# Later routings' digits: a 128x128 matmul replaced by VectorE block transposes and copies

## The edit

For the later routings, the step `digit` on TensorE is gone. After each count, VectorE gathers the counts into 32 partitions, adds them up, flags the reached levels, turns the 32 flags by a 32x32 block transpose so that every partition has them all, adds them, adds the digit before, copies the result to the other three groups of 32 partitions, and goes on to the next comparison. The counts move to slots 0, 3, 6, 9, 11, 13. The first routing keeps its matmuls. Four steps are reordered: `begin(1)` comes before the first pass's `xl`, and two `lo_m` go from there into that pass; ScalarE copies the last unit's rows ahead of the logits; GpSimd forms the first `prod` ahead of waiting for `npow`; and the state products write 48 rows and not 64, with the gap set to zero once.

```diff
+PLAN_LATER = {0: ("count", 0), 3: ("count", 1), 6: ("count", 2), 9: ("count", 3), 11: ("count", 4), 13: ("count", 5),
+              17: ("rows", 0), 19: ("before", 0), 23: ("tiles", 0)}
...
+            for b in (4, 6):
+                v.memset(bank[:, b, 0:NP * D], 0.0).then_inc(s_gapk, 1)
...
+                tp, halves = P // m, m // 32
+                for q in range(tp):
+                    for half in range(halves):
+                        row = q * m + half * 32
+                        inner.inc(v.tensor_copy(count4[:, half, :, q],
+                                                bank[row:row + 32, R, C_COUNT + q * E:C_COUNT + (q + 1) * E]))
+                dve.wait_ge(s_dve, order.at)
+                inner.step(v.tensor_reduce(total[:, 0:halves], count4[:, 0:halves, :, 0:tp], AX.X, ALU.add))
+                inner.step(v.tensor_tensor(reach2[:, 0:halves], total[:, 0:halves],
+                                           needc[0:32].unsqueeze(1).broadcast_to([32, halves, E]), ALU.is_ge))
+                inner.step(v.tensor_reduce(found[:, 0:halves], reach2[:, 0:halves], AX.X, ALU.max))
+                inner.step(v.transpose(turned_[:, 0:halves].rearrange("p a b -> p (a b)"),
+                                       found[:, 0:halves].unsqueeze(2).broadcast_to([32, halves, 32])))
+                inner.step(v.tensor_reduce(many_[:], turned_[:, 0:halves].rearrange("p a b -> p (a b)"), AX.X, ALU.add))
+                if w == 0:
+                    inner.step(v.tensor_scalar(digit[0:32], many_[:], float(1 << DIGITS[w][0]), None, ALU.mult))
                 else:
...
+                    inner.step(v.scalar_tensor_tensor(out=digit[0:32], in0=many_[:], scalar=float(1 << DIGITS[w][0]),
+                                                      in1=digit[0:32], op0=ALU.mult, op1=ALU.add))
+                for q in range(1, P // 32):
+                    inner.inc(v.tensor_copy(digit[q * 32:(q + 1) * 32], digit[0:32]))
+                dve.wait_ge(s_dve, order.at)
+                after_digit(inner, n)
...
-            lo_m(9)
-            lo_m(10)
+            begin(1)
...
-                    if first and f == 2:
-                        lo_m(11)
+                    if first and 2 <= f < 5:
+                        lo_m(7 + f)
...
-            begin(1)
-            expert(0, PLAN, first=True)
+            expert(0, PLAN_LATER, first=True)
...
+                if n == NU + 1:
+                    rows(n - 2, (n - 2) % 4)
                 if n >= 3:
                     logits(n - 3)
-                if 2 <= n < NU + 2:
+                if 2 <= n < NU + 1:
                     rows(n - 2, (n - 2) % 4)
...
+            bonus(0)
             pool.wait_ge(s_npow, 2)
...
-                    mm = pe.matmul(bank[64 * par:64 * par + 64, where, n * D:(n + 1) * D], flat[:, h * D:h * D + 64],
+                    mm = pe.matmul(bank[64 * par:64 * par + D, where, n * D:(n + 1) * D], kv[q][:, 0, h, :],
```

More of the change, by code:

```diff
@@ L52 @@
 PASSES = 2 * len(DIGITS)
-CNT_PHASE = 2 * PASSES + 3
+CNT_FIRST = 2 * PASSES + 3
+CNT_LATER = PASSES + 3
 PLAN = {0: ("count", 0), 1: ("digit", 0), 2: ("count", 1), 3: ("digit", 1), 5: ("count", 2), 6: ("digit", 2),
@@ L156, in build @@
         reach = sb("reach", [64, E])
-        count4 = sb("count4", [64, E, TP])
-        total = sb("total", [64, E])
+        reach2 = sb("reach2", [32, 2, E])
+        total = sb("total", [32, 2, E])
+        found = sb("found", [32, 2])
+        many_ = sb("many", [32, 1])
+        digit = sb("digit", [P, 1])
+        scratch_ = place[0]
         list4 = sb("list4", [LR, 2 * LT, TP])
+        count4 = at("count4", [32, 2, E, TP], F32, scratch_)
+        turned_ = at("turned", [32, 2, 32], F32, scratch_)
         lists = sb("lists", [LR, 2 * LT])
@@ L385, in _, with normal @@
             g.memset(ones[:], 1.0).then_inc(s_set, 1)
-            def products(u):
+            def normal(u):
                 q = u % Q
@@ L390, in products, with bonus @@
                 g.tensor_tensor(kv[q][:, 0], kv[q][:, 0], npow[:], ALU.mult).then_inc(s_knsc, 1)
+            def bonus(u):
+                q = u % Q
                 pool.wait_ge(s_scaled, u + 1)
@@ L405, in _ @@
                 if n < NU:
-                    products(n)
+                    normal(n)
+                if 1 <= n < NU:
+                    bonus(n)
                 if n >= 1:
@@ L596, in build @@
         FIRST_MARK, ROUTE_MARK, LAST_MARK = {}, {}, {}
-        FIRST_OPS, ROUTE_OPS, BEGIN_OPS = 67, 87, 8
+        FIRST_OPS, ROUTE_OPS, BEGIN_OPS = 67, 87 + 6 * 6 + 2 * 2, 8
         def thresholds(m):
@@ L736, in digit_of @@
             def digit_of(inner):
-                return bank[:, FIRST_DIGIT if inner.marks is FIRST_MARK else R, C_DIGIT:C_DIGIT + 1]
+                if inner.marks is FIRST_MARK:
+                    return bank[:, FIRST_DIGIT, C_DIGIT:C_DIGIT + 1]
+                return digit[:]
             def compare(inner, n):
@@ L768, in after_count @@
                 if inner.marks is FIRST_MARK:
-                    got = bank[0:m, R, C_COUNT:C_COUNT + E]
-                else:
[L771 to L781, removed]
+                    inner.step(v.tensor_tensor(reach[0:m, :], bank[0:m, R, C_COUNT:C_COUNT + E], needc[0:m, :],
+                                               ALU.is_ge))
+                    with nc.allow_low_precision("0 or 1 is exact"):
+                        inner.inc(v.tensor_reduce(flag[w][0:m, :], reach[0:m, :], AX.X, ALU.max))
@@ new lines, in after_count @@
+                    inner.mark(("flag", n))
+                    return
+                tp, halves = P // m, m // 32
[6 more added lines that the diff above has]
+                inner.step(v.tensor_reduce(total[:, 0:halves], count4[:, 0:halves, :, 0:tp], AX.X, ALU.add))
@@ L882, in after @@
             def after(inner, ph, what, n):
-                place_ = {"count": 2 * n + 1, "digit": 2 * n + 2, "rows": 2 * PASSES + 1,
-                          "before": 2 * PASSES + 2, "tiles": 2 * PASSES + 3}[what]
+                if inner.marks is FIRST_MARK:
+                    place_ = {"count": 2 * n + 1, "digit": 2 * n + 2, "rows": 2 * PASSES + 1,
+                              "before": 2 * PASSES + 2, "tiles": 2 * PASSES + 3}[what]
+                else:
+                    place_ = {"count": n + 1, "rows": PASSES + 1, "before": PASSES + 2, "tiles": PASSES + 3}[what]
+                    place_ += CNT_FIRST - CNT_LATER
                 if inner.marks is LAST_MARK:
-                    place_ -= 2 * PASSES + 1
-                dve.wait_ge(s_cnt, ph * CNT_PHASE + place_)
+                    place_ -= PASSES + 1
+                dve.wait_ge(s_cnt, ph * CNT_LATER + place_)
                 if what == "count":
@@ L928, in expert @@
                 if more:
-                    inner = resume(e + 1, ROUTE_MARK if plan is PLAN else LAST_MARK)
+                    inner = resume(e + 1, ROUTE_MARK if plan is PLAN_LATER else LAST_MARK)
                     if plan is PLAN_LAST:
@@ L978, in expert @@
                         turned(e + 1, k)
-                    if plan is PLAN:
+                    if plan is PLAN_LATER:
                         begin(e + 2)
@@ L998, in _ @@
                 turned(0, k)
-            begin(1)
-            expert(0, PLAN, first=True)
+            expert(0, PLAN_LATER, first=True)
             with dve.Fori(1, E - 2) as e:
-                expert(e, PLAN)
+                expert(e, PLAN_LATER)
             expert(E - 2, PLAN_LAST)
@@ L1056, in grow @@
                 where = 4 + 2 * (b % 2)
-                flat = kv[q][:].rearrange("p two h d -> p (two h d)")
                 for h in range(H):
                     n, par = h // 2, h % 2
-                    mm = pe.matmul(bank[64 * par:64 * par + 64, where, n * D:(n + 1) * D], flat[:, h * D:h * D + 64],
+                    mm = pe.matmul(bank[64 * par:64 * par + D, where, n * D:(n + 1) * D], kv[q][:, 0, h, :],
                                    kv[q][:, 1, h, :], start=True, stop=True, skip_group_check=True)
@@ L1192, in routing @@
                     if s_ in plan:
-                        sums(e + 1, *plan[s_], marks=ROUTE_MARK if plan is PLAN else LAST_MARK)
+                        sums(e + 1, *plan[s_], marks=ROUTE_MARK if plan is PLAN_LATER else LAST_MARK)
                 def bank_free(g):
@@ L1282, in _ @@
             keep_warm(12, 0)
-            expert(0, PLAN)
+            expert(0, PLAN_LATER)
             with pe.Fori(1, E - 2) as e:
-                expert(e, PLAN)
+                expert(e, PLAN_LATER)
             expert(E - 2, PLAN_LAST)
```

## The program it belongs to

```python
for t in range(S):                                   # recurrence, per batch and head
    cur = einsum('bhd,bhe->bhde', u[None] * kt, vt)
    y[:, :, t] = einsum('bhd,bhde->bhe', rt, state + cur)
    state = w[None, :, :, None] * state + einsum('bhd,bhe->bhde', kt, vt)
# routing: highest logit first, one expert a token, at most cap = N // E tokens an expert
for idx in np.argsort(-(x @ w_gate).flatten()):
    tok, e = int(idx) // E, int(idx) % E
    if assigned[tok] >= 0 or counts[e] >= cap: continue
    assigned[tok] = e; counts[e] += 1
for e in range(E):
    out[assigned == e] = maximum(x[assigned == e] @ w1[e], 0) @ w2[e]
h = maximum(maximum(out @ m1, out @ m2), out @ m3)   # shared block
result = h @ m_out
```

## The kernel as it stood

| | before |
|---|---|
| median of 3 runs | 709.92 us (709.78 to 712.36) |
| the profiled execution | 711.27 us, span 709.5 us |
| TensorE (PE) busy | 667.0 us, 94% |
| VectorE (DVE) busy | 466.7 us, 66% |
| chain that ended last | PE 89%, DVE 6%, issue 2% |

### Profiler output for the unedited kernel

How to read it: one execution, slowest core, us unless ns; L and a number is a source line. 1 busy time by engine, 2 the same in 40 slices (tenths; PEclk the granted TensorE clock), 3 DMA queues, 4 the chain that set the end, 5 groups by cost and what they waited for, 6 DMA issues and landing times.

```text
span 709.5 us, 15855 instructions
## 1 busy us (share of the span) xinstructions
PE 667.0 (94%) x6159; PEld 638.6 (90%) x6159; DVE 466.7 (66%) x1177; ACT 203.8 (29%) x412; POOL 173.8 (24%) x186
## 2 busy tenths in 40 slices
PE   6989999638999999999999999999999999999995
PEld 6879988527899999999999999999999999999995
DVE  8858876787776867685867567766866682362230
ACT  3323335303214411521152134213411431152121
POOL 6968877103012101210220031012101221010001
PEclk9989999759999999999999999999999999999998
DMA  8997884014023004100410050004002224000000
GB/s 200 250 251 219 225 268 172 35 60 153 0 84 130 34 1 168 46 33 0 177 44 22 0 210 23 11 17 193 33 0 104 107 84 162 0 12 23 1 1 33
DMA packets 18048, 63.62 MB, mean 90 GB/s; under 512 B 3280, under 2 KB 7120, under 8 KB 15952
## 3 DMA queue, kind: packets, MB, share of 16 engines
q0 software_dynamic: 5376, 34.61, 13.2%
q1 hardware_dynamic: 9168, 23.61, 12.4%
q10 hardware_dynamic: 3456, 4.72, 1.9%
HBM read 53.49 MB, written 9.44 MB: 89 GB/s over the span
## 4 chain that ended last, share of the span: by engine, by line
PE 89%; DVE 6%; issue 2%; POOL 1%; DMA 1%; ACT 0%; POOLq 0%; SPq 0%; ACTq 0%; DVEq 0%
PE bank L1183 25%; PE bank L1185 23%; PE bank L1184 23%; PE bank L1020 4%; PE bank L1044 3%; PE bank L1038 2%; PE bank L1060 2%; PE bank L1082 2%; PE bank L1073 1%; PE bank L1092 1%; PE bank L1144 1%; PE bank L1179 1%; DVE above L754 1%; DMA xg<-x_rows,ids 1%; DVE above L749 0%
## 5 line engine op out<-in xcount | busy, mean ns | idle before, releaser
L416 POOL DMA_INDIRECT raw<-in_w,w_row x16 | 17.5, 1094 | 235.4 <-issue 130.3
L452 POOL DMA_INDIRECT out<-ot,idsc x24 | 25.9, 1080 | 192.0 <-ACT ot L581 191.1
L1183 PE MATMUL bank<-hh,w2h 128*128 128x384 f32 x192 | 66.7, 347 | 1.4 <-DVE w2l L992 1.4
L1183 PE MATMUL bank<-xh,w1h 128*128 128x384 f32 x192 | 68.0, 354 | 0.0
L1184 PE MATMUL bank<-xl,w1h 128*128 128x384 f32 x192 | 64.7, 337 | 0.0
L1185 PE MATMUL bank<-xh,w1l 128*128 128x384 f32 x192 | 64.7, 337 | 0.0
L1185 PE MATMUL bank<-hh,w2l 128*128 128x384 f32 x192 | 64.5, 336 | 0.0
L1184 PE MATMUL bank<-hl,w2h 128*128 128x384 f32 x192 | 64.5, 336 | 0.0
L923 DVE TENSOR_TENSOR hl<-tmp_c,hh 128x384 fp32r<-128x384 f32 x48 | 26.8, 558 | 56.7 <-ACT hh L566 56.7
L563 ACT ACTIVATE tmp_a<-bank 128x384 f32<-128x384 f32 x48 | 23.6, 492 | 131.9 <-PE bank L1185 131.9
L553 ACT ACTIVATE hh<-bank 128x384 fp32r<-128x384 f32 x64 | 31.5, 492 | 77.2 <-PE bank L1185 77.1
(11 more groups left out here) (191 smaller groups left out, 1726.8 us busy)
## 6 DMA issues: line engine op xcount, KB each, us to landing
rk<-in_rk SPq DMA_DIRECT2D x48, 192.0 KB, 3.9
kv<-in_kv SPq DMA_DIRECT2D x24, 384.0 KB, 5.5
x_rows<-ysb ACTq DMA_DIRECT2D x24, 192.0 KB, 3.8
given_m<-in_m SPq DMA_DIRECT2D x3, 1152.0 KB, 12.2
given_m<-in_m_out SPq DMA_DIRECT2D x1, 1152.0 KB, 17.5
out<-ot,idsc POOLq DMA_INDIRECT x24, 2.6
xg<-x_rows,idg POOLq DMA_INDIRECT x21, 3.2
raw<-in_w,w_row POOLq DMA_INDIRECT x16, 7.9
```

The source lines that it names most:

```text
L416: g.indirect_dma_start(out=raw[i][:], out_offset=None, in_=(w1_d, w2_d)[i], in_offset=bass.IndirectOffsetOnAxis(ap=w_row[:, 0:1], axis=0), ...
L452: g.indirect_dma_start(out=out_d, out_offset=bass.IndirectOffsetOnAxis(ap=idsc[:, j:j + 1], axis=0), in_=ot[:, j, :], in_offset=None, boun ...
L1183: pe.matmul(out, wh_, ah, start=first, stop=False)
```

## Measured

The kernel needs nearly the same time, 0.4% more.

The changed kernel takes 713.2 us (median of 20 runs, 710.66 to 717.52), against 710.05 us for the kernel before (20 runs, 708.26 to 714.06): a ratio of 1.004, 95% interval 1.0023 to 1.0057. It is slower by about 3 us.

The account below looks back on a forecast made before the run. TensorE was taken to set the time in the expert passes, VectorE mattering only where a matmul waits. Zero for passes two to six, +2.8 - 1.1 - 0.5 = +1.2 us, shaded to 710.5 us, range 705.0 to 715.5.

Parts of the forecast that it names:

- The saved matmuls: Expert passes, TensorE: 36 digits gone at 0.16 us each on average save 5.9 us, about 1.0 a pass.
- The length of the new block: VectorE's count, digit and comparison in one block: about 2.5 us before the comparison, which adds 1.8, 4.3 in all.
- Passes two to six lose what they save: Expert passes two to six: new waits behind VectorE cancel the saved digit matmuls, zero net.
- the one for the seventh `hl`: Expert passes: the seventh `hl`, queued behind VectorE's late third block, comes about 0.65 us after the second matmul wants it.
- the one at the last count: Between counts 4 and 5 TensorE has only 4.4 us against 4.75 with latencies: 0.35 us more wait.
- The first pass, +2.8 us net: First expert pass: the later, longer third block on VectorE moves `w2l` back, where TensorE already waits 1.4 us; +2.8 net.
- The reordering, -1.1 us for `begin(1)` and -0.5 in the recurrence: Taking `begin(1)` forward removes a wait of 1.1 us; the reordering in the recurrence saves perhaps 0.5.
- the shading: The summed +1.2 us lowered to a forecast of 710.5 us, because broadcast copies may be cheaper than 0.2 us.
- slower by a dearer VectorE step (0.3 us each): New VectorE steps at 0.3 us, not 0.2: 6 passes x 0.9 us make 716 us; slower by over 0.5%, chance 0.24.

## Review

### Why the prediction was nearly right, and where it was not

The main cause: in the first expert pass the third count's block on VectorE, longer now by the transpose and its small steps, stands ahead of two thirds of `w2l`, the low part of the second weight. TensorE waits 4.51 us for it (1.36 before) and then runs at half its clock, which cost another 1.64. Two runs show it. With the third to sixth counts of this pass alone moved to later slots, so that `w2l` comes first, the pass took 3.26 us less and the kernel 710.05 us, a ratio of 1.0003 to the kernel before, where the change stands at 1.0040; with the wait left and filled by idle products the pass took 1.68 us less and the ratio was 1.0000. With the digits moved and nothing reordered the kernel is 0.97% slower, and that is nearly all in this pass (5.49 us of 6.1 in the trace); the reordering alone gives 0.57% back.

- **The saved matmuls**, forecast as 0.16 us each and 1.0 us a pass (36 of them as 5.9 us; 36 times 0.16 is 5.8): right. Six more such products a pass cost 1.15 us, and with the counts at later slots in all passes TensorE's work in a pass fell from 67.2 to 66.23 us.
- **The length of the new block**, forecast as 2.5 us up to the comparison, from 1.00 us for the first steps and seven more at 0.2 each: right in size, 2.52. There are eight more, and they took 0.19 us each from start to start, the 32x32 transpose too.
- **Passes two to six lose what they save**: right, +0.15 us each. Of the two waits that made it up, the one for the seventh `hl` was forecast as 0.65 us and cost 0.92 (256.64 to 257.56); the one at the last count was forecast as 0.35 and was at most 0.2.
- **The first pass, +2.8 us net**: the step that was mis-sized. The trace shows +4.63. The longer wait was foreseen, but the forecast has no term for what follows it. Over this wait the granted clock fell from 1.00 to 0.50, and the matmuls behind it started 0.32 us apart. Without these 1.64 us, 4.63 would be 2.99.
- **The reordering, -1.1 us for `begin(1)` and -0.5 in the recurrence**: the first came near its number from the wrong wait. The forecast took the longest of three waits for comparisons, 1.1 us; that one lies in the first routing and is still there after the change. The two that stood in the first pass were 0.7 and 0.2 us, and they are gone; the stretch that holds them is 1.28 us shorter. The second looks too small: the reordering alone took 707.89 us against 710.87, 3.0 less by the medians and 4 by the ratio, so 1.7 to 2.8 are left for the recurrence and its end. Single profiles do not settle it: those of five kernels with the reordered recurrence reach the first expert matmul between 166.21 and 170.32 us, those of three with the old one between 167.28 and 168.87.
- **Sum and range**: the sum was +1.2 us, shaded to +0.6 because the copies might be cheaper than 0.2; measured about +3, inside the range. The copies took 0.17 us each, but the block as a whole took what was forecast, so the shading is not borne out. That the sum came as near as it did is partly luck: by the two profiles the first pass lost 1.8 us more than forecast (4.63 against 2.8), and the stretches ahead of it gained 2.1 us more (3.66 against 1.6). The forecast of slower by a dearer VectorE step (0.3 us each) did not come true.

Open: the profiles differ by 1.7 us, the medians by 3. The stretch at the lower clock lasted 3.7 us in the profile of the changed kernel and 5.6 in that of the digits moved alone, behind the same wait, so its length varies. The mean granted clock of the timed runs fits a longer one there: 0.9635 over 20 runs of the changed kernel, 0.9675 over 31 of the kernel before, 0.9693 over 10 with the wait filled. As time at the lower of the two levels (twice the missing share, times the span, idle time included) that is an estimated 52, 46 and 44 us, where the profile of the changed kernel, at 0.967, has 47. Filling the wait also gave back 2.4 us by the medians, and not only 1.64. In which stretch the timed runs were longer at the lower clock, no run shows.

### What to carry to other kernels

Work taken off the engine that sets the time is won only if the engine that takes it over has room in that stretch: find what stands behind it in the same queue, and where the queue is fullest. Here five passes had just enough room and one had none. And a wait is costed with what follows it: look at the granted clock behind the longest idle stretch.

### What the runs showed of the hardware

- The granted clock fell from 1.00 to 0.50 over a wait of 4.51 us in which TensorE had no work. It did not fall over one of 1.36 us in the kernel before, nor over the long wait when 40 idle transposes filled it. The lower level shows as 0.32 us from start to start against 0.17. The Trainium skill, "TensorE: Matmul & The Clock Gate", Part 1, has the half-rate clock as the default state that activity releases; the traces agree.
- A narrow product is not cheap by its size. Sets of one to three 128x1 matmuls put into a stream of 128x384 ones cost 0.19 us a set on average, about as much as one wide matmul (0.17 to 0.18).
- Small steps on VectorE cost nearly the same over the sizes seen here: 0.17 us for a sum of 32x32, 0.17 for each of three copies of 32x1, 0.20 for a 32x32 transpose, 0.23 for 32x64. The Trainium skill, "VectorE: DVE Perf Modes", section "The TRN2 errata", says that operations that read SBUF pay a fixed extra latency per instruction; these rows agree as far as their time hardly grows with size.
